# Attention of a fused kernel: where the low parts of a pair of heads are made, and where ScalarE's copies stand

### Which function is being tuned?

```python
q_bits = (np.einsum('bhsd,dk->bhsk', q, proj) > 0)      # 6 bits; k_bits alike
mask = q_bucket[:, :, :, None] == k_bucket[:, :, None, :]
scores = scale * np.matmul(q, k.transpose(0, 1, 3, 2))
scores = np.where(mask, scores, -1000000000.0)
scores = scores - np.max(scores, axis=-1, keepdims=True)
attn = np.exp(scores)
attn = attn / (np.sum(attn, axis=-1, keepdims=True) + 1e-09)
return np.matmul(attn, v)
```

### What was edited?

The low parts of a pair were made by GpSimd together, ahead of the additions of the odd head. Now the queries' is made in the odd head, behind the addition of key tile 2, and the keys' in the even head that follows, at the same place; the counter `s_low` rises by one for each of them. GpSimd's low part of the weight tile stands behind the head's last addition. ScalarE's high parts stand behind key tile 2 instead of 0, its two copies of the weight tile behind key tile 5. SyncE issues in head h the second fill of head h+2, the loads of weights and values, and then the first fill of head h+3; before, it issued both fills of head h+3 and then the loads.

```diff
--- before.py
+++ after.py
@@ -376,15 +376,18 @@
                 for r, x in zip(R[p % 2], (qT, kT)):
                     sp.dma_start(r, x[p:p + 1].rearrange("o d s -> d (o s)")).then_inc(ld_r[p % 2], 16)
 
-            def fill(h):
+            def fill_first(h):
 
                 sp.wait_ge(s_high, 2 * (h // 2) + 2)
                 sp.wait_ge(s_bits, h // 2 + 1)
                 wait(sp, s_st, 2 * KT * (h - SETS + 1))
                 for n in range(2):
                     fill_1(sp, h, n)
-                sp.wait_ge(s_low, h // 2 + 1)
+
+            def fill_second(h):
+
                 for n in range(2):
+                    sp.wait_ge(s_low, 2 * (h // 2) + n + 1)
                     fill_2(sp, h, n)
 
             def load_v(h):
@@ -407,16 +410,19 @@
             load_v(0)
             sp.dma_start(gcol[:, :], g_ln).then_inc(s_g, 16)
             load_w(0)
-            fill(2)
+            fill_first(2)
+            fill_second(2)
 
             for h in range(HEADS):
                 if h % 2 == 0 and h // 2 + 2 < PAIRS:
                     load(h // 2 + 2)
-                if h + 3 < HEADS:
-                    fill(h + 3)
+                if 1 <= h < HEADS - 2:
+                    fill_second(h + 2)
                 if h + 1 < HEADS:
                     load_w(h + 1)
                     load_v(h + 1)
+                if h + 3 < HEADS:
+                    fill_first(h + 3)
                 if h == 0:
                     sp.dma_start(wg[:, :, :], w_gates.rearrange("p (k n) -> p k n", k=KB)).then_inc(s_w, 16)
                     sp.wait_ge(s_zero, 2)
@@ -1076,7 +1082,7 @@
             act.wait_ge(s_bits, 1)
             for h in range(2):
                 fill_1(act, h, 1)
-            act.wait_ge(s_low, 1)
+            act.wait_ge(s_low, 2)
             for h in range(2):
                 fill_2(act, h, 1)
             high_parts(1)
@@ -1084,21 +1090,18 @@
             act.wait_ge(s_ones, SETS + 1)
 
             for h in range(HEADS):
-                weights_of(h, 0, 0)
-                weights_of(h, 0, 1)
+                for kt in (0, 1, 2):
+                    weights_of(h, kt, 0)
+                    weights_of(h, kt, 1)
                 if h % 2 == 1 and h // 2 + 2 < PAIRS:
                     high_parts(h // 2 + 2)
-                weights_of(h, 1, 0)
-                weights_of(h, 1, 1)
+                for kt in (3, 4, 5):
+                    weights_of(h, kt, 0)
+                    weights_of(h, kt, 1)
                 weights_scaled(h)
-                weights_of(h, 2, 0)
-                weights_of(h, 2, 1)
                 if h == HEADS - 1:
                     act.wait_ge(s_rows0, 16 * SLOTS)
                 weights_high(h)
-                for kt in (3, 4, 5):
-                    weights_of(h, kt, 0)
-                    weights_of(h, kt, 1)
                 if h >= HEADS - 3 and h < HEADS - 1:
                     act.wait_ge(s_fin, HEADS // 2)
                     take(h - HEADS + 3, h - HEADS + 3, True)
@@ -1237,13 +1240,12 @@
                 pool.memset(words(A1[t][D:P, :]), 0.0).then_inc(s_zeros, 1)
             pool.wait_ge(s_zeros, SETS)
 
-            def low_parts(p):
+            def low_part(p, n):
 
                 pool.wait_ge(s_hash, p + 1)
-                for n, (r, high) in enumerate(zip(R[p % 2], (Hq, Hk))):
-                    pool.wait_ge(s_high, 2 * p + n + 1)
-                    m = pool.tensor_tensor(r.bitcast(F32R), r, words(high), ALU.subtract)
-                m.then_inc(s_low, 1)
+                pool.wait_ge(s_high, 2 * p + n + 1)
+                r = R[p % 2][n]
+                pool.tensor_tensor(r.bitcast(F32R), r, words((Hq, Hk)[n]), ALU.subtract).then_inc(s_low, 1)
 
             def add(h, kt):
 
@@ -1265,16 +1267,18 @@
                 src = xT[:, ds(n, 1), :, :].rearrange("p o k q -> p (o k) q")
                 pool.tensor_tensor(xcl[b], src, words(xch[b]), ALU.subtract).then_inc(m_xc, 1)
 
-            low_parts(0)
-            low_parts(1)
+            for p in range(2):
+                for n in range(2):
+                    low_part(p, n)
 
             for h in range(HEADS):
-                if h % 2 == 1 and h // 2 + 2 < PAIRS:
-                    low_parts(h // 2 + 2)
                 add(h, 1)
+                add(h, 2)
+                if 2 <= (h + 3) // 2 < PAIRS:
+                    low_part((h + 3) // 2, 1 - h % 2)
+                for kt in range(3, KT):
+                    add(h, kt)
                 weights_low(h)
-                for kt in range(2, KT):
-                    add(h, kt)
                 if h >= HEADS - 3 and h < HEADS - 1:
                     take(h - HEADS + 3, h - HEADS + 3, True)
 
```

### What does the profiler show before the change?

How to read it: one execution, slowest core, us unless ns; L and a number is a source line. 1 busy time by engine, 2 the same in 40 slices (tenths; PEclk the granted TensorE clock), 3 DMA queues, 4 the chain that set the end, 5 groups by cost and what they waited for, 6 DMA issues and landing times.

```text
span 657.1 us, 9800 instructions
## 1 busy us (share of the span) xinstructions
PE 581.0 (88%) x2886; PEld 435.5 (66%) x2887; DVE 403.6 (61%) x573; ACT 260.7 (40%) x419; POOL 269.3 (41%) x188
## 2 busy tenths in 40 slices
PE   3789999999999999999999996108999999999994
PEld 1556565565556566888888875006888888888883
DVE  3749888898889658656655662733245645645611
ACT  1254546454555532222222242223345555545510
POOL 4378888788797963222322235440000100000001
PEclk9989999999999999999999997557999999999998
DMA  6789596796663003000000003276244655665400
GB/s 189 168 229 234 134 254 169 179 236 153 181 165 90 12 1 129 0 1 0 0 0 0 0 1 128 84 268 225 97 154 177 230 208 178 223 227 179 152 20 31
DMA packets 39266, 83.90 MB, mean 128 GB/s; under 512 B 7485, under 2 KB 10429, under 8 KB 39232
## 3 DMA queue, kind: packets, MB, share of 16 engines
q1 hardware_dynamic: 31376, 71.04, 36.7%
q10 hardware_dynamic: 5616, 6.12, 3.6%
q0 software_dynamic: 2240, 6.31, 2.5%
HBM read 52.09 MB, written 12.35 MB: 98 GB/s over the span
## 4 chain that ended last, share of the span: by engine, by line
PE 71%; DMA 6%; ACT 6%; DVE 5%; issue 4%; ACTq 2%; POOL 2%; SPq 2%; DVEq 0%; POOLq 0%
PE PS L504 9%; PE PS L492 5%; PE PS L472 4%; PE PS L493 4%; PE PS L644 4%; PE PS L665 4%; PE PS L646 3%; PE PS L645 3%; PE PS L577 3%; PE PS L667 3%; PE PS L666 3%; PE PS L579 3%; PE PS L578 3%; PE PS L537 3%; PE PS L535 3%
## 5 line engine op out<-in xcount | busy, mean ns | idle before, releaser
L1042 ACT ACTIVATE at_PT<-PS 128x384 f32<-128x384 f32 x192 | 85.1, 491 | 104.2 <-PE PS L493 103.4
L964 DVE TENSOR_TENSOR at_W<-at_raw,at_W 128x2048 f32 (+1 forms) x30 | 68.0, 2290 | 72.4 <-ACT at_W L1110 69.8
L1256 POOL TENSOR_TENSOR at_acc<-at_acc,at_PT 128x768 f32<-128x768 f32 x64 | 107.9, 1686 | 10.4 <-ACT at_PT L1042 4.8
L731 DVE TENSOR_REDUCE sb_nm<-PS 128x1 f32<-128x768 f32 x96 | 90.1, 955 | 22.5 <-PE PS L472 18.2
L1331 POOL DMA_INDIRECT out<-at_yb,sb_to x16 | 15.8, 985 | 200.0 <-DVE at_yb L976 200.0
L1110 ACT ACTIVATE at_W<-at_raw 128x2048 f32 (+1 forms) x32 | 60.4, 1910 | 62.9 <-issue 33.7
L492 PE MATMUL PS<-at_A,at_B 102*128 102x384 f32 x192 | 75.5, 393 | 7.9 <-ACT at_PT L1042 7.9
L504 PE MATMUL PS<-at_PT,at_V 128*64 128x385 f32 x384 | 68.5, 490 | 2.2 <-ACT at_PT L1042 2.2
L1286 POOL TENSOR_TENSOR at_cn<-at_eb,sb_mv 128x1024 f32<-128x1024 f32 x12 | 22.7, 1893 | 108.8 <-DVE sb_mv L789 108.8
L493 PE MATMUL PS<-at_A,at_B 128*128 128x384 f32 x192 | 66.9, 349 | 0.0
L472 PE MATMUL PS<-at_B,at_A 76*128 76x384 f32 x192 | 57.3, 387 | 6.9 <-DMA at_B<-at_HB 4.9
(11 more groups left out here) (154 smaller groups left out, 1098.7 us busy)
## 6 DMA issues: line engine op xcount, KB each, us to landing
at_raw<-w SPq DMA_DIRECT2D x32, 1024.0 KB, 5.5
at_A<-at_H SPq DMA_DIRECT2D x32, 192.0 KB, 2.7
at_B<-at_H SPq DMA_DIRECT2D x28, 192.0 KB, 3.7
rows_by_expert<-at_empty SPq DMA_DIRECT2D x19, 257.0 KB, 5.7
at_XS<-rows_by_expert ACTq DMA_DIRECT2D x17, 256.0 KB, 2.7
at_stg<-w_solu SPq DMA_DIRECT2D x16, 256.0 KB, 4.4
at_V<-vP SPq DMA_DIRECT2D x16, 192.0 KB, 4.4
at_Re<-qT SPq DMA_DIRECT2D x4, 384.0 KB, 5.1
```

The costliest lines, as they stand in the source:

```text
L731: dve.tensor_reduce(nm[:, col:col + 1], slot(h, j), AX.XY, ALU.max, negate=True).then_inc(s_nm, 1)
L1042: fn(PT[:, kt, g, 0:HALF], PS[:, STB + g, 0:HALF], ACT.Exp, scale=SCALE).then_inc(s_exp, 1)
L1256: pool.tensor_tensor(total, PT[:, 0, :, 0:HALF] if kt == 1 else total, PT[:, kt, :, 0:HALF], ALU.add).then_inc(s_acc, 1)
```

### How long did it take before?

| what | before |
|---|---|
| median of 3 runs | 658.6 us (657.96 to 660.07) |
| profiled execution, its time / its span | 659.02 us / 657.1 us |
| TensorE matmul busy | 581.0 us, 88% of the span |
| VectorE / ScalarE / GpSimd busy | 403.6 / 260.7 / 269.3 us |
| TensorE busy from 85 to 112 us (one pair of heads) | 25.81 of 27 us, granted clock 1.00 |
| GpSimd busy in the same stretch | 22.82 us |
| share of the DMA engines' time in it | 0.78 |
| second fills and high parts, median from issue to landing, A / B | 2.7 / 3.7 us |

### Faster or slower?

Slower: a run takes 1.6% more time than it did.

The changed kernel takes 670.08 us (median of 4 runs, 666.95 to 670.59) against 659.01 us before (4 runs, 657.96 to 660.07). The ratio is 1.016, with a 95% interval from 1.0139 to 1.0181: slower by 11 us.

A forecast was written before the change was run, and what follows sets the result against it. TensorE was taken to set the pace in attention. Per pair 2.0 + 0.5 - 0.9 = 1.6 us, less slack about 1.2, times six: 7 us slower, 665.5 us, 8 times in 10 between 655 and 673.

The forecast's parts named there:

- two terms: Per pair, TensorE's wait for the odd head's first fill, about 2 us, and for its second fill, perhaps 0.5 us more.
- three terms of my sum: Per pair: 2.0 us for the late first fill, plus 0.5 for the second, minus 0.9 for waits removed: 1.6 us.
- slack: An allowance that took the sum from 1.6 us to about 1.2 us a pair.
- moving ScalarE's copies: In odd heads, TensorE's six waits for the exponential go: 4.5 us, nearly 0.9 a pair; ceiling about 5 us.
- the keys' low part ends at 91.8 us: In an even head, GpSimd's two additions and low part, from 86.75 us, end then; SyncE's second fill waits for it.
- the main term: Odd head, key tile 2: first fill lands near 101.5 us, wanted at 99.3; TensorE waits about 2 us a pair.
- the odd head's second fill lands near 105.5: ScalarE's new high parts wait for it, in front of key tile 3's exponential: perhaps 0.5 us more a pair.

### Why was the prediction right, and where its terms were not?

I forecast 665.5 us (655 to 673) and a slower kernel, and 670.08 us was measured. The direction and the mechanism held: work that must be issued early was placed in one in-order queue behind a wait for GpSimd. The sizes of two terms were exchanged. The three terms of my sum make 9.6 us for six pairs, which I cut to 7 for slack; they measured 8.3. Outside of the sum lie a gain of 2.5 us and two losses of 3.0 us each. That the total came out only 4.6 us off is in part luck.

The main cause of the measured outcome: ScalarE may write the high parts of the next pair of heads only when the transfers of the odd head's high and low parts (its second fill) have landed, and that fill is now the last of SyncE's issues behind the keys' low part. ScalarE waited for it six times, 19.2 us in all, and TensorE behind it 8.5 us in five of the six pairs, after which its clock fell to 1.2 GHz in places. With buffers of their own for the high parts, and all issues and places kept, the kernel took 653.3 us, 0.9942 of the time before, instead of 1.016: this wait and what followed from it cost about 14 us (0.022 of 658 us) in a change that is otherwise a gain.

- Step: moving ScalarE's copies from behind key tile 0 of the odd head to behind key tile 2 takes away six waits of TensorE, 4.5 us. It held. They are gone in the changed kernel and in all variants, and with the two low parts made together the stretch from TensorE's first to its last work on the values went from 211.1 to 206.1 us. That kernel took 650.7 us against 657.9, rather more than this: its first work on the values also began 1.9 us earlier.
- Step: the keys' low part ends at 91.8 us and holds SyncE's queue until then. It held: 91.4 in the trace.
- Step: the first fill (high parts and hash bits of the odd head) then comes about 2 us too late, and this is the main term. It was mis-sized: TensorE waited 0.45 to 1.3 us for it, 4.3 us in six pairs. I had added 2.2 us for the two loads' issues, from a stretch in which they had taken 0.85 and 1.31 us; the trace of the changed kernel has 1.3 us from the first of them to the fill behind them. An issue's time in one place of the queue was carried to another. The fill's last transfer also let TensorE go on 2.0 us after its issue (97.35 to 99.36), the lower end of my 2 to 3.5 us, where the sum used 3.0. Putting the first fill ahead of the queue's wait, which also shortens ScalarE's waits from 19.2 to 8.5 us, gave 652.0 us, and buffers of their own for the high parts 653.3. The difference is not what the waits for the first fill are worth: the intervals overlap, and the kernel with the fill ahead has a wait of 3.1 us at 50.4 us that the other hasn't, with a granted clock of 0.97 from 30 to 85 us where the other has 1.00. What the waits cost apart from the 4.3 us of idle time was not measured.
- Step: the odd head's second fill lands near 105.5 and costs perhaps 0.5 us a pair. The landing was nearly right (104.85); the cost was 1.9 us in four pairs and 0.66 in a fifth. The 0.5 us came from a TensorE already 2 us late by the first wait. The two waits are on one chain, measured from the same low part, so what the first doesn't take, the second does: 0.45 + 1.94 = 2.4 us in the pair shown, where I had 2.5. That is why these two terms came out right together in spite of their parts.
- Left out of the sum, a gain: before, TensorE waited 2.5 us once more for an exponential, at 45.7 us in the first odd head, and its clock fell behind that. The changed kernel doesn't have this wait.
- Left out of the sum, a loss: the clock. Against the kernel before, the granted clock fell from 1.00 to 0.97 in the two stretches of 55 us from 85 to 195 us; from 30 to 85 us it is 0.97 in both. An estimate from that is 110 times 0.03, or 3.3 us; the waits leave 3.0 us of the growth inside attention to it. With the ScalarE wait removed it was 1.00 in all three stretches. The Trainium skill's page "TensorE: Matmul & The Clock Gate" (section "What's actually happening") says that the clock follows how busy TensorE has been of late; the trace agrees in so far as the matmuls of attention, from 37 us on, went from 0.34 to 0.52 us only behind such waits, from 77.5, 108.2 and 166.3 us on, but behind the wait that ended at 136.7 us they did not.
- Left out of the sum, another loss: 3.0 us of the growth of the span lie behind attention, 408.5 us before and 411.5 after. TensorE's waits there are nearly the same, 43.9 and 44.4 us. The granted clock is not: in stretches of 60, 60, 40, 100 and 100 us from the end of attention (one of 40 us, mostly idle, left out ahead of the last two) it was 1.00, 1.00, 0.94, 0.99 and 1.00 before and 0.97, 1.00, 0.96, 0.97 and 1.00 after. An estimate from that is 3.0 us. With the high parts in their own buffers the clock was as after and the remainder 411.6 us in the profiled execution; with the low parts together it was 408.2. So ScalarE's wait doesn't make it. It may not belong to the change at all: ten executions of the kernel with own buffers lie in two groups, six from 652.3 to 653.5 us and four from 655.4 to 656.7, and the profiled one is in the upper; of four of the changed kernel one took 666.95 us and three 670.0 to 670.6. What sets the clock there stays open.

### What carries over to other kernels?

When a producer is split or moved later, list what stands behind its consumer's wait in the same in-order queue, down to the last item, and look who waits for that: here the costly wait was not for the part that came late but for the fill issued 9.6 us behind it. Where two waits hang on one chain, size the chain's end and not each wait. Of three cures, making the part early again, putting what is ready ahead of the wait, and a second buffer so that nobody waits for the last item, each turned the loss of 1.6% into a gain of 0.6 to 1.1%. Then look at the start as well: in two of the three cured kernels the first odd head still had the wait, 2.3 and 3.1 us of TensorE's time.

### What did the runs show of the hardware?

- The time of an issue on SyncE's queue varies with its place: the same load of weights took 0.33, 0.59, 0.85 and 1.43 us, the values' load 0.33 to 1.31 us. The Trainium skill's page "DMA: Bandwidth & Descriptors" (section "Anatomy of one DMA — SWDGE (gpsimd) path") says that a semaphore wait for a transfer is served by the sequencer that issues it, and not by the DMA engines. The trace agrees: six waits of 6.7 us on average for a low part held back all later issues of the queue, including the first fill, whose data was ready: in the kernel that issues it ahead of the wait, it was issued from 82.85 us on and the low part ended at 90.1.
- A transfer of 192 KB landed 3.84 us after its issue with the DMA engines 0.92 busy in that stretch, and the median of such transfers was 3.7 us before. The landing hardly changed; the moment of issue did.
- What a wait of TensorE costs beyond itself: with the first fill made late by 4.2 us a pair, the granted clock went as low as 0.87 over 51 us, and the stretch from the first to the last work on the values took 32.9 us longer than before, 19.7 us in waits and 13.2 us in matmuls that took longer. In attention, from 37 us on, and over the traces of all six kernels, the matmuls went from 0.34 to 0.52 us behind each wait of 2.3 to 4.7 us, behind three of the four of 1.9 to 2.0 us, and behind none of up to 1.3 us.
